# The memory product of an attention kernel, one matmul of 64 rows per block and head

### What does this kernel compute?

```python
local = softmax(causal(q @ k.T / 8)) @ v
q_p = phi(q)                                              # where(x > 0, x, exp(x) - 1) + 1
mem_ret  = np.einsum('bhsd,bhde->bhse', q_p, M_prev)      # 64 x 64 per head
mem_norm = np.einsum('bhsd,bhd->bhs', q_p, z_prev)[..., None] + 1e-06
mem_out = mem_ret / mem_norm
g = 1.0 / (1.0 + np.exp(-beta))[None, :, None, None]
return g * mem_out + (1 - g) * local
```

### Which lines change?

A block's product is made of two matmuls, one for each head, with that head's 64 rows of `phi` and of `Maug` and its 65 columns. Each head has a bank (5 x 65 columns). Both banks are awaited before the first matmul, and both signalled after the last. VectorE awaits the whole product, and reads by head in place of by group of blocks.

```diff
-        NM = 512 // DA
...
             def keep_memory(p):
-                parts = ((0, NM), (NM, NT))
-                for j, (i0, i1) in enumerate(parts):
-
-                    dve.wait_ge(mem_done, 2 * p + j + 1)
-                    got = bank("mem", p, j)[:, 0:(i1 - i0) * DA].rearrange("p (i h d) -> p i h d", h=2, d=D + 1)
-                    ins = nc.vector.tensor_scalar(c_mem[:, 0, i0:i1], got[:, :, :, D], 1e-6, None, ALU.add)
+                dve.wait_ge(mem_done, 2 * p + 2)
+                got = [bank("mem", p, h)[:, 0:NT * (D + 1)].rearrange("p (i d) -> p i d", d=D + 1) for h in range(2)]
+                for h in range(2):
+                    ins = nc.vector.tensor_scalar(c_mem[:, 0, :, h], got[h][:, :, D], 1e-6, None, ALU.add)
                 mlink(ins)
...
-                for j, (i0, i1) in enumerate(parts):
-                    got = bank("mem", p, j)[:, 0:(i1 - i0) * DA].rearrange("p (i h d) -> p i h d", h=2, d=D + 1)
-                    nc.vector.tensor_tensor(t_mem[:, i0:i1], got[:, :, :, 0:D],
-                                            c_mem[:, 2, i0:i1].unsqueeze(3).to_broadcast([P, i1 - i0, 2, D]),
+                for h in range(2):
+                    nc.vector.tensor_tensor(t_mem[:, :, h, :], got[h][:, :, 0:D],
+                                            c_mem[:, 2, :, h].unsqueeze(2).to_broadcast([P, NT, D]),
                                             ALU.mult).then_inc(mem_kept, 1)
...
                 pe.wait_ge(mz_loaded[p % 2], (p // 2 + 1) * 16 * 4)
-                for j, (i0, i1) in enumerate(((0, NM), (NM, NT))):
-                    wait_bank("mem", p, j)
-                    for i in range(i0, i1):
-                        last = nc.tensor.matmul(bank("mem", p, j)[:, (i - i0) * DA:(i - i0 + 1) * DA],
-                                                phi[p % 2][:, i * P:(i + 1) * P], Maug[p % 2][:, :], start=True, stop=True)
-                    last.then_inc(mem_done, 1)
+                for h in range(2):
+                    wait_bank("mem", p, h)
+                for i in range(NT):
+                    for h in range(2):
+                        d = slice(h * D, (h + 1) * D)
+                        last = nc.tensor.matmul(bank("mem", p, h)[:, i * (D + 1):(i + 1) * (D + 1)],
+                                                phi[p % 2][d, i * P:(i + 1) * P], Maug[p % 2][d, h * (D + 1):(h + 1) * (D + 1)],
+                                                start=True, stop=True)
+                last.then_inc(mem_done, 2)
```

### Where does the old version spend its time?

The page is one execution under the profiler, slowest core; times in us unless marked ns, Lnnn a source line. Parts: engine busy times, 40 slices in busy tenths (PEclk is TensorE's granted clock), DMA queues, the critical chain, the costliest instruction groups (busy, mean ns, idle before and its releaser), DMA issues.

```text
span 738.3 us, 13722 instructions
## 1 busy us (share of the span) xinstructions
PE 676.1 (92%) x4974; PEld 481.1 (65%) x4974; DVE 256.2 (35%) x755; ACT 262.0 (35%) x713; POOL 144.7 (20%) x140
## 2 busy tenths in 40 slices
PE   6999999999999847999933999999999999999993
PEld 3666666676666634666622777677667767776771
DVE  4666766766675681333326000010001001000100
ACT  4776666667665273333330111111111111111110
POOL 4112222131221002333320111111111111111111
PEclk9999999999999977999965899999999999999998
DMA  6446476466521704999976010101576010101000
GB/s 131 109 142 176 113 213 158 126 165 167 138 69 41 259 7 132 392 386 382 377 243 221 29 43 28 43 18 39 201 283 255 11 43 21 37 28 37 32 25 14
DMA packets 108974, 98.44 MB, mean 133 GB/s; under 512 B 76616, under 2 KB 81752, under 8 KB 108928
## 3 DMA queue, kind: packets, MB, share of 16 engines
q1 hardware_dynamic: 97088, 86.89, 36.8%
q0 software_dynamic: 5200, 10.58, 4.6%
q10 hardware_dynamic: 6640, 0.34, 0.6%
HBM read 89.82 MB, written 12.62 MB: 139 GB/s over the span
## 4 chain that ended last, share of the span: by engine, by line
PE 86%; DMA 5%; DVE 3%; issue 2%; ACT 1%; POOLq 0%; POOL 0%; ACTq 0%; DVEq 0%
PE out_ps L1423 20%; PE pS L1410 16%; PE out_ps L1248 8%; PE ring L1221 6%; PE pS L1187 6%; PE ring L1410 5%; PE out_ps L1454 4%; PE pS L1434 4%; PE pS L1207 3%; PE ring L1259 2%; PE ring L1371 2%; PE ring L1168 2%; DMA x_mid<-gate_pairs 1%; PE ring L1269 1%; ACT pT L695 1%
## 5 line engine op out<-in xcount | busy, mean ns | idle before, releaser
L1423 PE MATMUL out_ps<-w,probs 128*128 128x512 f32 x272 | 119.5, 592 | 0.0
L805 ACT ACTIVATE probs<-pS 128x256 f32<-128x256 f32 x66 | 25.4, 385 | 235.0 <-PE pS L1410 235.0
L1410 PEld LDWEIGHTS pS<-probs,w 128*128 128x128 f32 x816 | 95.5, 195 | 8.7 <-issue 7.6
L1410 PE MATMUL pS<-probs,w 128*128 128x128 f32 x816 | 95.7, 277 | 0.7 <-ACT probs L771 0.7
L1423 PEld LDWEIGHTS out_ps<-w,probs 128*128 128x128 f32 x272 | 50.4, 190 | 56.9 <-issue 56.9
L695 ACT COPY pT<-ring 128x384 f32<-128x384 f32 (+2 forms) x128 | 58.1, 493 | 71.1 <-PE ring L1221 70.3
L1143 DVE TENSOR_SCALAR pT<-out_ps,this_gate 128x512 f32<-128x512 f32 x22 | 16.5, 750 | 189.7 <-PE out_ps L1423 189.7
L719 ACT ACTIVATE probs<-pS,nmax 128x128 f32<-128x128 f32 (+3 forms) x128 | 66.2, 533 | 3.8 <-DVE nmax L921 2.7
L921 DVE TENSOR_REDUCE nmax<-pS 128x2 f32<-128x256 f32 (+1 forms) x64 | 51.3, 822 | 44.9 <-PE pS L1195 34.9
L609 POOL DMA_INDIRECT probs<-x_mid,next_ids x34 | 34.0, 1001 | 145.2 <-PE ring L1371 132.8
L1248 PE MATMUL out_ps<-pT,w 128*64 128x128 f32 (+3 forms) x896 | 60.6, 271 | 0.8 <-DVE w L912 0.8
(11 more groups left out here) (229 smaller groups left out, 901.4 us busy)
## 6 DMA issues: line engine op xcount, KB each, us to landing
w<-in_moe_w_dram SPq DMA_DIRECT2D x104, 512.0 KB, 8.5
x<-in_moe_w_dram SPq DMA_DIRECT2D x24, 512.0 KB, 10.0
x_mid<-x SPq DMA_DIRECT2D x8, 640.0 KB, 5.7
w<-in_q_dram SPq DMA_DIRECT2D x32, 128.0 KB, 2.4
w<-in_v_dram SPq DMA_DIRECT2D x32, 128.0 KB, 2.5
w<-in_k_dram SPq DMA_DIRECT2D x30, 128.0 KB, 2.5
probs<-x_mid,next_ids POOLq DMA_INDIRECT x34, 3.4
w<-in_q_dram SPq DMA_DIRECT2D x16, 32.0 KB, 2.6
```

Of the source, the lines that this page charges most:

```text
L1410: last = nc.tensor.matmul(h_ps[f // 2][:, f % 2 * U:(f % 2 + 1) * U], w1_sb[n][:, c, f * P:(f + 1) * P], xT[:, c, :], start=c == 0, stop=c ...
L1423: last = nc.tensor.matmul(y_ps[:, :], hT[:, f, :], w2_sb[n][:, f, :], start=f == 0, stop=f == FC - 1)
```

### What were the times without the change?

| | before |
|---|---|
| time, median of 3 | 740.94 us |
| profiled execution: its time / its span | 740.07 / 738.3 us |
| granted TensorE clock, mean | 0.958 |
| busy: TensorE matmul / weight load | 676.1 us (92%) / 481.1 us (65%) |
| busy: VectorE / ScalarE / GpSimd | 256.2 / 262.0 / 144.7 us |
| TensorE's share of the chain that ended last | 86% |
| of it the memory product (L1259) | 2% |
| L1259: matmul passes, mean of one | 160, 275 ns |

### What did the forecast say?

The in-order matmul queue on TensorE was taken to bound the attention stage. Dearer passes and the wait for both banks together gave 0.4 to 0.95 us per pair, likeliest 0.6, over 16 pairs about 9.5 us: 750 us, range 742 to 757.

### What happened to the run time?

The changed kernel takes 750.9 us (median of 4 runs, 750.16 to 752.12) against 740.8 us before on the same chip (4 runs, 740.38 to 741.23). The profiled execution spans 748.4 us against 738.3.

A forecast was written before the change was run, and what follows sets the result against it.

The forecast's parts named there:

- The total: Whole kernel: 0.4 to 0.95 us more per pair of heads, likeliest 0.6, times 16 about 9.5 us, 750 us in all.
- The product's cost: Attention's memory product: 20 shorter passes take 1.4 to 1.7 us against 1.12 for 10, 0.3 to 0.55 us more per pair.
- The wait: Start of the memory product: awaiting both banks, the second emptied by ScalarE's probability copy, moves it by up to 0.4 us.
- VectorE gives no slack back: Attention: VectorE's first read awaits the whole product and its last copy only just precedes the output's transposes; no separate size.
- The way to the other side: Memory product: two heads' passes run side by side, 0.7 us, 0.42 less; with the wait hidden 734 us; faster 0.13.
- the first term of the forecast: Attention's memory product: 20 shorter passes in place of 10 cost 0.3 to 0.55 us more per pair.

### Why was the prediction right in its total and wrong in its terms?

Main cause: all matmuls of the memory product now wait for both PSUM banks, and the second bank is being emptied by ScalarE at that moment. In the old kernel the first three blocks went into the free bank meanwhile. With the old matmuls unchanged and only this wait moved to the front, the kernel took 751.36 us against 740.89 before (ratio 1.0138, interval 1.012 to 1.0155), and 9.0 of the 9.8 us that the changed attention lost are lost there as well. (The other 1.5 of its 10.5 us lie behind the attention, where its TensorE was granted a lower clock for a while.) The changed kernel took 750.9 us.

- **The total: right.** It was forecast at 750 us with a likeliest loss of 0.6 us per pair; 750.9 us and 0.61 us per pair were measured. Two of its terms were mis-sized in opposite directions, so that the total came so close is luck.
- **The product's cost: wrong, and this is the step that failed.** The forecast gave 20 shorter passes 0.3 to 0.55 us more than the 10 longer ones. From the product's first pass to the values it took 1.262 us against 1.211 before, and against 1.285 for the old matmuls behind the same wait. So the 20 passes cost no more than the 10. The forecast charged each pass by the sum of its weight columns and streamed columns. That sum does not hold here: passes with 128 weight columns in the same rows of the array start 0.109 to 0.112 us apart whether they stream 130 columns, 128 or 65. The values passes that served as the second point of the sum, at 0.046 us each, hid this: they alternate between two halves of the array and start in pairs, one pair every 0.058 us, so a pass of 64 weight columns takes 0.058 us in its half.
- **Why 20 passes cost as much as 10.** While the two heads alternate, the passes start 36 and 75 ns apart, two in 0.111 us: as much as one old pass. With the heads one after the other the passes of one head started 0.112 us apart, the product took 1.952 us and the kernel 762.96 us. So the 64-row halves do run beside each other, if neighbouring matmuls go to different halves. (They then also go to different banks, and no run separates the two.) The Trainium skill, page "TensorE: Matmul & The Clock Gate", section "LDWEIGHTS (loading the stationary operand)", states that a load takes its columns divided by 1.2 in nanoseconds, whatever its rows; by that an estimated 107 ns for 128 columns. The spacing of 0.112 us with 64 rows and with 128 agrees, though the trace's record of a single load is longer, 0.183 to 0.192 us. By the same page, section "Part 3: Packing small matmuls — row/col tiling", a load overlaps running matmuls only where the row group differs. The gain from alternating, 1.262 against 1.952 us, agrees with that; the word "only" does not show here, for in the same rows the spacing is 0.112 us with 65 streamed columns and with 130, so the longer stream adds nothing to the load there either.
- **The wait: right in kind, too small.** Up to 0.4 us was given; the start moved by 0.50 us (0.605 - 0.109, from the last transpose to the first pass), and with the old matmuls behind this wait another 0.07 was lost as the passes started again. The forecast counted to the end of ScalarE's copy. It left out the 0.10 us from there to the first load, and the second pass that follows the first late (0.186 us in place of 0.112).
- **VectorE gives no slack back: right.** Where VectorE also awaited the whole product, a pair took 14.98 us against 14.93 with the wait of TensorE alone: 0.05 us per pair, 0.9 us in all.
- **The way to the other side** was that the two heads run beside each other and the wait is hidden, 734 us. The first half came true, but the pair of passes takes 0.111 us and not the 0.07 that the sum of columns gave, so it saves nothing. The second half did not come true.

The sum per pair: 0.50 for the wait at the start, 0.05 from the product's first pass to the values, 0.05 for VectorE, together 0.60 of the 0.61 measured.

The trace of the kernel before already held the price of a pair of 64-row passes. Its scores alternate between the two heads too, with 64 rows and 128 weight columns. In this group the loads start in pairs 7 ns apart, one pair every 0.108 to 0.112 us (start us, us, engine, line, operation):

```profile
149.10 0.52 PEld L1187 LDWEIGHTS pS<-w 64*128 64x128 f32 x8 [0.17 <-issue]
```

Ten such pairs are 1.1 us, what the old product cost. Read from there, the first term of the forecast would have been about nothing.

### What carries over to other kernels?

A matmul loop that is split so as to alternate between two PSUM banks needs both banks at its start, and where a ring of banks is tight the second may be the one that another engine is emptying just then: look in the timeline at when its last reader ends before merging two waits into one. Halving the rows of an fp32 matmul gains nothing when the weight loads set the pace, and it cost 0.69 us per product here when neighbouring matmuls went to the same half of the array. To price a pass, take the distance between the starts of equal passes, not the mean duration or a sum of columns, and see whether the rows that you take it from alternate.

### What did the runs show of the hardware that was not expected?

- Behind another pass in the same rows, an fp32 pass with 128 weight columns cost 0.112 us with 64 rows and 65 streamed columns, as with 128 rows and 130 columns.
- With one head's five matmuls queued behind the other's, the weight loads around the change of heads started 50 to 61 ns apart, and 0.112 us apart before and behind. So the two heads' passes seem to interleave there by themselves; the trace does not tell which head a pass belongs to. These shorter distances are why the product took 1.95 us and not 20 x 0.112 = 2.2.
- With one head after the other and its own bank already free, the first 64-row pass started 0.202 us after the last 128-row transpose, where a 128-row pass followed after 0.109. In the kernel before, too, 0.203 us lie between the last 128-row and the first 64-row transpose of the inputs, in each of 14 places. In the changed kernel the bank's wait covers this: its start, 0.605 us after the transpose, is that of the old matmuls behind the same wait. The Trainium skill, page "TensorEngine Tiling (Array Packing)", section "Key Properties", says that changing the tiling mode drains the engine and gives no price; this agrees, with 0.09 us more than without a change.
- In the 8 us behind the attention TensorE's clock was granted at half for about 3.4 us in the kernel before and 6.4 us with the old matmuls behind the wait for both banks. In the 4 us ahead the engine had been busy for 1.71 us in both. This moved that kernel's time by 1.5 us though the code there is the same.
